# GpSimd rounds the last weight chunk itself, two output matrices likewise; dummy products in four steps; a split waits for a sum

### What does this kernel compute?

```python
attn = softmax(where(mask, q @ k.T / 8, -1e9)) @ v          # 4 x 8 x 576 x 64
logits = x @ w_gate                                         # x: 4 x 576 x 512
e = argmax(logits)  # or the expert of the token before, where x @ w_local >= 0
out = p[e] * (relu(x @ w1[e]) @ w2[e])                      # 512 -> 1024 -> 512
gate = sigmoid(sum_k conv_w[k] * x_shifted_by_k)            # 5 taps
result = (gate * (x @ w_val)) @ w_out
```

### What does the change do?

The last chunk of each of experts 1 to 7 is no longer loaded by the casting queue. GpSimd rounds it from `stage` and then subtracts. The same is done for `w_val` and `w_out`. `split_first` waits, at chunks 0 and 2, until the logits sum of the batch before is done. In the convolution stage TensorE makes 8 products of 512 columns, whose result nobody reads, at the end of each of steps 0 to 3 (`keep_clock`, which was there before, for other places).

```diff
+CAST_LOADS = (CHUNKS // 2, CHUNKS - 1)          # CHUNKS is 4
...
-                for c in range(i * CHUNKS // 2, (i + 1) * CHUNKS // 2):
+                for c in range(i * CHUNKS // 2, CAST_LOADS[i]):
...
+            def round_high(high, raw):
+
+                rounded[0] += 1
+                g.tensor_copy(high, raw).then_inc(high_rounded, 1)
+                po.wait_ge(high_rounded, rounded[0])
+
             def split(e, c, buf):
 
-                po.wait_ge(high_loaded[c], 16 * e)
+                if c < CHUNKS - 1:
+                    po.wait_ge(high_loaded[c], 16 * e)
...
+                if c == CHUNKS - 1:
+                    round_high(high, stage[:, c % 2, :])
                 g.tensor_tensor(low, stage[:, c % 2, :], high.bitcast(F32), ALU.subtract).then_inc(split_done, 1)
...
             def split_first(c):
 
+                if c % 2 == 0:
+                    po.wait_ge(logits_ready, c // 2 + 1)
                 po.wait_ge(raw_loaded[c % 2], 16 * (c // 2 + 1))
...
-                g.tensor_copy(w_high[:, 0, at], stage[:, c % 2, :]).then_inc(high_ready, 1)
-                po.wait_ge(high_ready, c + 1)
+                round_high(w_high[:, 0, at], stage[:, c % 2, :])
...
-                for i, (w, high) in enumerate(((w_val, wv_high), (w_out, wo_high))):
-                    po.dma_start(rows_of(high[:], MODEL), w.rearrange("(k p) f -> p k f", p=128)
-                                 ).then_inc(out_loaded[i], 16)
                 for i, (high, low) in enumerate(((wv_high, wv_low), (wo_high, wo_low))):
-                    po.wait_ge(out_loaded[i], 16)
                     po.wait_ge(raw_loaded[i], 16 * (2 * WEIGHTS_AFTER + 2))
+                    round_high(high[:], stage[:, i, :])
                     g.tensor_tensor(low[:], stage[:, i, :], high[:].bitcast(F32), ALU.subtract).then_inc(out_weights, 1)
...
                 if n > 0:
                     value(n)
+                if n < KD:
+                    keep_clock(wo_high, 8, 6)
                 for tau in c_outs[n]:
                     project(tau)
```

More of the change, by code:

```diff
@@ L298, in build @@
         split_done = sem("split_done")
-        high_ready = sem("high_ready")
         row_gathered = [sem(f"row_gathered{i}") for i in range(RING)]
@@ L320, in build @@
         probs_ready = sem("probs_ready")
-        out_loaded = [sem(f"out_loaded{i}") for i in range(2)]
+        high_rounded = sem("high_rounded")
         y_filled = sem("y_filled")
@@ L591, in load_high @@
             def load_high(e, buf, i):
-                for c in range(i * CHUNKS // 2, (i + 1) * CHUNKS // 2):
+                for c in range(i * CHUNKS // 2, CAST_LOADS[i]):
                     dst = w_high[:, bass.ds(buf, 1), c * CHUNK:(c + 1) * CHUNK].rearrange("p o n -> p (o n)")
                     po.dma_start(rows_of(dst, (FF, MODEL)[i]), raw_chunk(e, c)).then_inc(high_loaded[c], 16)
+            rounded = [0]
+            def round_high(high, raw):
+                rounded[0] += 1
+                g.tensor_copy(high, raw).then_inc(high_rounded, 1)
+                po.wait_ge(high_rounded, rounded[0])
             def split(e, c, buf):
-                po.wait_ge(high_loaded[c], 16 * e)
+                if c < CHUNKS - 1:
+                    po.wait_ge(high_loaded[c], 16 * e)
                 others = int((e, c) >= (WEIGHTS_AFTER, 2))
```

### What does the profiler show before the change?

One profiled execution on the slowest core, in us unless ns is written; L12 is line 12 of the kernel. 1 busy time (PEld: TensorE's weight loads), 2 busy tenths in 40 slices (PEclk: granted clock), 3 DMA queues, 4 the chain that ended last, 5 costly groups with the idle time before them and its releaser, 6 DMA issues.

```text
span 576.6 us, 10031 instructions
## 1 busy us (share of the span) xinstructions
PE 545.2 (95%) x3253; PEld 462.7 (80%) x3253; DVE 263.6 (46%) x849; ACT 216.4 (38%) x505; POOL 287.8 (50%) x212
## 2 busy tenths in 40 slices
PE   7998999996799999999999999999998786999997
PEld 4886889985578888888888888888886686999986
DVE  3776677767521221121221121221123599989700
ACT  4874677771021121121221221211223365565322
POOL 7237367001468459742473957695754426521210
PEclk9997999996799999999999999999999589999999
DMA  9876499228598989959489779989843511311012
GB/s 242 281 241 227 93 331 315 74 45 278 157 297 280 374 309 310 393 210 314 157 261 372 253 288 320 387 275 353 289 151 96 164 36 42 106 41 51 38 73 93
DMA packets 60068, 124.22 MB, mean 215 GB/s; under 512 B 9648, under 2 KB 17840, under 8 KB 59632
## 3 DMA queue, kind: packets, MB, share of 16 engines
q0 software_dynamic: 18336, 54.80, 29.4%
q1 hardware_dynamic: 34624, 55.66, 28.8%
q10 hardware_dynamic: 7056, 13.05, 6.7%
HBM read 100.09 MB, written 23.41 MB: 214 GB/s over the span
## 4 chain that ended last, share of the span: by engine, by line
PE 89%; DVE 6%; issue 2%; ACT 2%; DMA 1%; ACTq 0%; DVEq 0%; PEldq 0%; POOLq 0%
PE bank L1225 61%; PE bank L1246 8%; PE bank L1268 6%; PE bank L1391 4%; PE bank L1255 3%; PE bank L1291 2%; PE bank L1362 2%; DVE gate_acc L1031 2%; PE bank L1280 1%; PE bank L1454 1%; PE bank L1232 1%; DVE cT_low L1019 1%; DMA x_in<-x_tokens,token_idx 1%; DVE gated L1040 0%; PE bank L1434 0%
## 5 line engine op out<-in xcount | busy, mean ns | idle before, releaser
L606 POOL TENSOR_TENSOR w_low<-stage,w_high 128x2048 fp32r<-128x2048 f32 x28 | 129.1, 4624 | 46.4 <-DMA stage<-in_moe_w 31.3
L1074 ACT ACTIVATE probs<-shifted,negmax 96x128 f32<-96x128 f32 x192 | 66.4, 394 | 36.7 <-DVE negmax L800 18.5
L1225 PE MATMUL bank<-w_high,x_high 128*128 x184 | 75.4, 410 | 1.8 <-DVE x_low L975 1.7
L1225 PE MATMUL bank<-w_high,h_high 128*128 x184 | 74.0, 402 | 0.0
L975 DVE TENSOR_TENSOR x_low<-bank,x_high 128x512 fp32r<-128x512 f32 x25 | 17.3, 691 | 122.0 <-ACT x_high L1121 122.0
L1225 PE MATMUL bank<-w_high,x_low 128*128 x184 | 73.0, 397 | 0.0
L1225 PE MATMUL bank<-w_low,x_high 128*128 x184 | 72.7, 395 | 0.0
L1225 PE MATMUL bank<-w_high,h_low 128*128 x184 | 72.0, 391 | 0.0
L1225 PE MATMUL bank<-w_low,h_high 128*128 x184 | 71.7, 390 | 0.0
L1121 ACT CAST x_high<-bank 128x512 fp32r<-128x512 f32 x25 | 14.7, 588 | 140.9 <-PE bank L1362 140.9
L1138 ACT CAST h_high<-bank 128x512 fp32r<-128x512 f32 x50 | 26.9, 590 | 103.6 <-PE bank L1391 97.9
(11 more groups left out here) (192 smaller groups left out, 1080.2 us busy)
## 6 DMA issues: line engine op xcount, KB each, us to landing
stage<-in_moe_w SPq DMA_DIRECT2D x32, 1024.0 KB, 7.6
w_high<-in_moe_w POOLq DMA_DIRECT2D x28, 1024.0 KB, 11.1
y_sorted<-y_sb ACTq DMA_DIRECT2D x25, 256.0 KB, 5.6
x_sorted<-gathered SPq DMA_DIRECT2D x21, 256.0 KB, 8.5
x_in<-x_sorted ACTq DMA_DIRECT2D x21, 256.0 KB, 5.9
vwin<-in_v POOLq DMA_DIRECT2D x3, 1560.0 KB, 9.5
out<-o_sb SPq DMA_DIRECT2D x18, 256.0 KB, 2.0
kT<-in_k POOLq DMA_DIRECT2D x24, 152.0 KB, 4.3
```

Of the source, the lines that this page charges most:

```text
L606: g.tensor_tensor(low, stage[:, c % 2, :], high.bitcast(F32), ALU.subtract).then_inc(split_done, 1)
L1074: a.activation(probs[:, j % 2, u, :], shifted[:, j % 2, u, :], ACT.Exp, bias=negmax[:, j % 2, u:u + 1], scale=-1.0).then_inc(exp_done, 1)
L1225: ins = mm(dst, l, r, start=first and i == 0, stop=last and i == 2)
```

### How fast was the old version?

| what | value |
|---|---|
| median of 3 runs | 579.06 us (576.04 to 588.6) |
| profiled execution | 578.36 us, span 576.6 us |
| PE busy | 545.2 us (95% of the span) |
| DVE / ACT / POOL busy | 263.6 / 216.4 / 287.8 us |
| chain that ended last | PE 89%, DVE 6%, issue 2% |
| mean granted TensorE clock | 0.961 |
| granted clock at 44 to 48, 48 to 52, 52 to 56, 56 to 60 and 60 to 70 us | 1.00, 0.77, 0.50, 0.50, 0.98 |
| granted clock at 450 to 460 and 460 to 470 us | 0.51, 0.83 |
| POOL cast of one 128x2048 chunk (x4) | 1886 ns |
| POOL subtraction of one chunk in the expert stage (x28) | 4624 ns |
| starts of two successive 512-column products in an expert tile | 419.95, 420.18 us |

### Faster or slower?

The edit saved 1.5% of the run time.

The changed kernel takes 568.86 us (568.66 to 569.24, four executions) against 583.83 us for the kernel before in the same comparison (576.04 to 589.6, four). The ratio is 0.985 with a 95% interval of 0.9805 to 0.9895. On two more chips, with 19 executions each, the kernel before took 576.71 us (567.89 to 589.48) and 575.79 us (568.76 to 587.26); on the second of them the changed kernel took 568.2 us (567.64 to 568.5). So the kernel before has a wide spread that reaches down to the time of the changed one, and the changed kernel has almost none: on these two chips 14 of the 38 executions of the kernel before took under 574 us, and the slowest of the changed kernel's eight executions on two chips took 569.24.

A forecast was written before the change was run, and what follows sets the result against it. The prediction took TensorE to bound the kernel nearly everywhere. From 579.06 us it took 8.5 off for attention, counted 0 for the casts and added 0.5 for the dummy products: 571 us, range 566.5 to 576.

The forecast's parts named there:

- the loads of k as marks of progress: Attention: loads of k mark pairs of heads; two pairs take 22.7 us, the next 7.1, so 8.5 us are lost.
- the whole 8.5 us: Attention: with the split behind the logits sum, stall and low clock should both go, minus 8.5 us.
- the casts as 0: Expert stage: seven casts add 13 us to GpSimd, but TensorE waits for no split; counted 0.
- 4.4 us to spare: Expert stage: the last split, called the tightest, ends at 427.8 us, its products start at 432.2; the slack holds two casts.
- plus 0.5 us: Conv steps 0 to 3: VectorE sets the pace; 32 dummies cost 7.3 us of TensorE, mostly in gaps; plus 0.5 us.
- The slower outcome that the prediction named: Expert stage and convolution: GpSimd's 13 us delay splits, dummies add 7 us, giving 591 us; slower by over 2%: chance 0.04.

### Why was the prediction right in the time, and where its parts were wrong?

The main cause of the gain is the wait that puts GpSimd's first splits behind VectorE's logits sum. When GpSimd's subtraction of a 128x2048 chunk starts just before that sum, which adds two tables in SBUF, the sum takes 4.3 to 4.6 us instead of 0.21 and ends with the subtraction. TensorE runs dry behind it, for 2.70 and 0.37 us in the trace of the forced meeting, and its granted clock falls from 1.00 (2.4 GHz) to 0.50 (1.2 GHz) for 6 us and more. When the wait was replaced by one that makes the two meet, the changed kernel took 576.09 us instead of 568.2 on the same chip. A smaller part of the gain, some 3 us, comes from the casts.

*The size of a meeting.* The prediction took the loads of k as marks of progress and read from their distance that the meeting loses 8.5 us. That was right for the traced execution: four pairs of heads took 36.89 us before and 28.39 after, 8.50 less. The forced meeting cost 6.96 us by the same marks and 7.9 in the medians. Its low clock was shorter, 0.50 from 51 to 57 us against 51 to 60. Counting work by marks in two stretches of one trace was the right method. The sum's own 4.3 us would have given about half: in the forced meeting the stall was 3.84 us and the low clock behind it another 3.12 us, told apart by filling TensorE's wait with dummy products, with which the clock stayed at 1.00.

*Whether it always happens.* The prediction took off the whole 8.5 us, as if the one traced execution stood for all of them, and that step failed. The meeting depends on when a raw chunk lands. The kernel before took 567.89 to 589.48 us over 19 executions on one chip, seven of them under 574 us. With the wait alone added ten of eleven took under 574 us; the median fell from 576.71 to 570.88, while the fastest executions did not get faster. A changed kernel without the wait took 570 and 572 us in two executions and 582 and 586 in the others, and in the trace of the first its sum began 0.03 us ahead of the subtraction and took 0.21 us. What the wait removes is a meeting that comes by chance. The measured times before the change had said so, with three of them from 576.04 to 588.6 us, and the prediction didn't ask why.

*The mechanism.* Every long sum in the nine traces ends within 0.1 us of the end of the operation that GpSimd had begun: 4.32, 4.55 and 4.56 us long with the subtraction, 0.34, 0.51, 1.05, 1.06, 1.65 and 1.69 us with the cast. The mask operations of VectorE, which read one operand from PSUM, kept 0.28 us beside such subtractions. The Trainium skill gives a reason in "SBUF — State Buffer", section "Who interferes with whom": "A DVE instruction with two SBUF inputs contends with a GpSimd instruction that reads SBUF". For such a pair the same page of the Trainium skill says in "Summary: rules for kernel authors" that the second one to issue is fully blocked until the first finishes. The traces agree with both: a sum that began 0.03 us behind the subtraction took 4.55 us, and one that began 0.03 us ahead took 0.21 us.

*The casts.* The prediction counted the casts as 0, because the last split of expert 7 (GpSimd's making of the low part of one weight chunk) had 4.4 us to spare. That was the wrong split. The second half of an expert's up products needs chunk 1, and in the profile before, that split ended at 413.75 and the first of these products began at 413.89:

```profile
409.13 4.62 POOL L606 TENSOR_TENSOR w_low<-stage,w_high 128x2048 fp32r<-128x2048 f32 x1
...
413.45 0.39 PE L1225 MATMUL bank<-w_high,x_low 128*128 x1
413.89 0.49 PE L1225 MATMUL bank<-w_high,x_high 128*128 x1
```

A product there starts every 0.23 us, and this one came 0.44 us after its predecessor; the wait was too short for the list of waits. Other executions paid more: one of the kernel before with a few dummy products added waited 2.94 us there, and that tile took 17.16 us instead of 12.25. With 1 MB per expert less to load, the same split ends at 396.93 in the changed kernel, some 7 us ahead of its use, although GpSimd makes seven casts, 13 us, more. With the wait alone the median was 570.88 us, with wait and casts 567.69 on the same chip: 3.2 us. The traces don't account for all of it: without casts that tile was longer than the others by 0.34, 1.23 and 4.9 us in three traces, with casts never in six.

*The dummy products.* The prediction gave the dummy products of the convolution plus 0.5 us and said VectorE sets the pace there. The runs fit that and can't tell 0.5 from 0. The dummies do keep the clock at 1.00 from 450 to 480 us, where the changed kernel without them has 0.72 from 455 to 460 and 0.81 from 465 to 470. But the stretch from the last transposes of `hidden` to the end took 141.63 us before, 141.63 and 140.60 in two traces of the changed kernel, and 140.2 without the dummies. They fill TensorE's idle time, and the chain that ended last passes through all four groups of them, from 451 to 470 us: a dummy in the chain is not work that the end needed.

So the forecast of 571 us came near the measured 568.86 partly by luck: 8.5 us for a stall that comes only in some executions was too much, 0 for casts worth about 3 was too little, and the two errors offset each other. The base was a draw as well: the kernel before had a median of 579.06 us when the prediction was made and 583.83, 576.71 and 575.79 later. The slower outcome that the prediction named, GpSimd's 13 us turning into waits of TensorE, did not come: GpSimd had time to spare, as it idled 46.4 us before its 28 expert subtractions in the kernel before, 31.3 of it for loads of raw chunks, and 20.1 us in the changed one.

Left open: no execution above 579 us was traced, so what makes the slowest ones (up to 589 us) isn't shown; two meetings in one execution, or one meeting and a late split of chunk 1, would fit. The execution in which the logits came back 4.33 us late by DMA was seen once, with the casts absent, and what set it off wasn't tried.

### What carries over to other kernels?

When a tuned kernel's executions spread by 3% and more, look for two engines that meet by chance, and order them by a semaphore on the side that can spare the time: here GpSimd idled 2.9 us that it didn't need. Price such a meeting by marks of progress (two pairs of heads in 22.7 us where 14.2 were due), since the low clock behind a stall may cost nearly as much as the stall: 3.1 us against 3.8 here. A producer's slack has to be read at the first use of every piece, and a product 0.2 us late is already a sign that it has none. Fill a wait with dummy products only where the wait comes nearly every time: here that gave 2.6 us back with the meeting forced, and cost 3.0 us in an execution without one.

### What did the runs show of the hardware?

- A 96x54 addition on VectorE with both operands in SBUF took 0.21 us alone and 0.34 to 4.56 us when a cast or subtraction of GpSimd on 128x2048 had started first, until that operation ended. When VectorE was 0.03 us ahead, in one case, it took 0.21 us and GpSimd's subtraction 4.59 us, where the others in attention took 4.51 to 4.54.
- After TensorE had waited 2.70 us and then 0.37 us, the granted clock was 0.50 for some 7 us; after waits of 2.47 and 0.36 us in the kernel before it was 0.50 for some 10 us. With 14 products of 512 columns in that gap it stayed at 1.00, behind an equally long sum of VectorE.
- The pitch of an expert tile was 12.29 us in four traces and 12.25 in five, at a granted clock of 1.00. The expert code doesn't explain it: the kernel before and the changed kernel each showed 12.29 in one variant and 12.25 in another, which differed only in the attention stage.
